# Attention in front of two feed-forward layers on one core: scores and softmax by half of the tokens with both head groups in one step, memory of a group apart from them, and first loads in longer runs

## What was changed

Attention is cut in two parts that move apart. The *memory* part (S_PHI to S_KMT) still goes by groups of four heads, two groups ahead. It keeps the scaled memory in kvm, now by one VectorE instruction over 128 partitions in place of two by VectorE and two by ScalarE, and ScalarE copies both transposes at once into kvT, one of two buffers a batch, rows 0 to 63 for the even group and 64 to 127 for the odd. The *softmax* part (S_Q0 to S_PT) goes by halves of 288 tokens, all eight heads of the batch, one half ahead: q of the half lies as q_sq with both groups, the scores are eight matmuls of 64x32 parts with 288 columns, one group's into each of two banks, and the scale 1/8 is put into the exp. A softmax part of 288 tokens is as large as one of a group before (128x576), and there are as many of them, 16; at the start there is one where there were two, and half 14 now has one. pT has two buffers in place of four, and `up1` waits for it at each half. The waits of the scores stand in `up1` of step 10, between its first and second group.

phi, k, v, q, p and kvT have homes of their own. phi and k are laid out by head, so that 768 and 1536 bytes lie together on both sides of a load (before 128 and 256), one transfer each for a group; v goes in four, q in 16 transfers of 36 KB for a half (8 of 72 KB for a group before). The moving operand of a memory matmul takes k and v, which now lie apart, as two runs of 65 words (`keys_values`). The next group's phi, k and v wait for kv_done of the group before, q for qT_made.

At the start, SyncE issues w1_in's first quarter behind q; the exp table is loaded by a small activation of its own ahead of the first stage; the first softmax's multiplication is VectorE's; and of the first two items the second goes to two accumulator banks.

The diff, cut to its core:

```diff
@@ TensorE
                     for j in range(CH):
                         for h in range(MAC):
                             lm = slice(h * M, (h + 1) * M)
-                            mm = nc.tensor.matmul(ps[lm, t.bank, 0:KVW], t.rows[0:ROWS, j, lm], t.kv[0:ROWS, j, h],
+                            mm = nc.tensor.matmul(ps[lm, t.bank, 0:2 * VW], t.rows[0:ROWS, h, j], keys_values(t, h, j),
                                                   start=(j == 0), stop=(j == CH - 1))
...
-                    pe.wait_ge(kmT_copied, g + 1)
-                    pe.wait_ge(qT_made, nth(g, 1))
-                    for b in range(2):
-                        for p in range(2):
-                            lm = slice(p * 2 * M, (p + 1) * 2 * M)
-                            mm = nc.tensor.matmul(ps[lm, t.bank + b, 0:HALF], t.kmT[:, lm],
-                                                  t.qT[:, p, b * HALF:(b + 1) * HALF], start=True, stop=True)
+            def scores_inputs(v, groups, items):
+                pe.wait_ge(kvT_made, groups)
+                if beyond(items):
+                    pe.wait_ge(w1_lo_made, 2 * items)
+                pe.wait_ge(qT_made, 2 * (v + 1))
+            def scores(buf):
+                for h in range(MAC):
+                    for gi in range(2):
+                        rows, lm = slice(gi * DH, (gi + 1) * DH), slice(h * M, (h + 1) * M)
+                        mm = nc.tensor.matmul(ps[lm, ATT + gi, 0:HALF], kvT[buf][rows, 0, lm], qT[rows, h],
+                                              start=True, stop=True)
+                mm.then_inc(scores_done, 1)
...
-                if f == 0 and parity == 0:
-                    pe.wait_ge(pT_lo_made, u + 2)
+                if f == 0:
+                    pe.wait_ge(pT_lo_made, u + 1)
...
                 for gi in range(2):
+                    if gi == 1 and S_SCORES in stages_at(u, f):
+                        scores_inputs(u + 1, u + AHEAD + 1 if S_KMT in stages_at(u, STEP_OF[S_KMT]) else GROUPS,
+                                      item_index(u, parity, 0 if parity else 3) + 1)
@@ keys and values of a memory matmul
+        def keys_values(t, h, j):
+            i = h * CH + j
+            apart = K_WORDS + i
+            return t.kv[0:ROWS, i * DH:i * DH + 2 * apart].rearrange("p (k c) -> p k c", k=2)[:, :, 0:VW]
@@ ScalarE, the start
-            for h in range(MAC):
-                act.dma_start(B_.rows[0:ROWS, :, h * M:(h + 1) * M], phi_d[:, 2 * h + 1]).then_inc(B_.phi_loaded, 16)
-            for h in range(MAC):
-                act.dma_start(B_.kv[0:ROWS, :, h, 0:DH], k_d[:, 2 * h + 1]).then_inc(B_.kv_loaded, 16)
-                act.dma_start(B_.kv[0:ROWS, :, h, DH:2 * DH], v_d[:, 2 * h + 1]).then_inc(B_.kv_loaded, 16)
...
+            act.dma_start(B_.rows[0:ROWS], phi_d[:, 0, 1]).then_inc(B_.phi_loaded, 16)
+            act.dma_start(B_.k[0:ROWS], k_d[:, 0, 1]).then_inc(B_.kv_loaded, 16)
+            for h in range(MAC):
+                act.dma_start(B_.v[0:ROWS, h, :, 0:DH], v_d[:, 0, 1, h]).then_inc(B_.kv_loaded, 16)
+            act.wait_ge(zeros_ready, 1)
+            nc.scalar.activation(g1[0][:, 0:1], one_half[:, 0:1], ACT.Exp)
@@ VectorE, the start
+            for stage in SOFTMAX[:-1]:
+                softmax(0, stage, 0)
+            turn_back(0, 0)
+            item_lo(0, 0, HID, 0)
+            low_part(0, 0)
+            item_lo(0, 0, HID, 1)
+            item(1, 1, ACC + 2)
@@ SyncE
-            def loads_behind(g, follower, gi):
-                sp.wait_ge(qT_made, nth(g, 1))
-                load_q(follower, gi, A)
-                sp.wait_ge(scores_done, g + 1)
-                load_kv(follower, gi, A)
-                sp.wait_ge(pT_made, g + 1)
-                load_phi(follower, gi, A)
+            def loads_behind(u, b, gi):
+                sp.wait_ge(kv_done, u + AHEAD + 1)
+                load_memory(b, gi)
+                sp.wait_ge(qT_made, 2 * (u + 2))
+                load_q(b + gi - 1, 1 - gi)
```

More of the change, by code:

```diff
@@ L99, in build @@
         pT_at = at
-        pT_hi = [place(f"pT_hi{i}", [S], F32R, at + i * PT_BYTES) for i in range(4)]
-        pT_lo = [place(f"pT_lo{i}", [S], F32R, at + i * PT_BYTES + S * 4) for i in range(4)]
-        pT_raw = [place(f"pT_raw{i}", [S], F32, at + i * PT_BYTES + S * 4) for i in range(4)]
+        pT_hi = [place(f"pT_hi{i}", [2, HALF], F32R, at + i * PT_BYTES) for i in range(2)]
+        pT_lo = [place(f"pT_lo{i}", [2, HALF], F32R, at + i * PT_BYTES + S * 4) for i in range(2)]
+        pT_raw = [place(f"pT_raw{i}", [S], F32, at + i * PT_BYTES + S * 4) for i in range(2)]
@@ L103, in build @@
+        q_sq = place("q_sq", [4, TBH, SQ], F32, a_q)
+        qT = place("qT", [4, HALF], F32, at + 2 * PT_BYTES)
+        p_sq = place("p_sq", [TB, M], F32, at + 2 * PT_BYTES + 2 * Q_BYTES)
+        kvT = [place(f"kvT{i}", [2, P], F32, at + 2 * PT_BYTES + 3 * Q_BYTES + i * 2 * P * 4) for i in range(2)]
+        assert 3 * Q_BYTES + 4 * P * 4 <= 2 * PT_BYTES
         at += 4 * PT_BYTES
         a0 = at
-        vT = place("vT", [P], F32, at)
         at += 2 * 4 * P * 4
-        small = ctx.enter_context(nc.sbuf_tensor("stats", [P, 3 + 4 * TB], F32))
@@ L114, in attention_set @@
             t.kvm = place("kvm" + tag, [6, DH], F32, at_kvm)
-            t.kmT = t.kvm[:, 4:6].rearrange("p a b -> p (a b)")
             t.row_max = t.kvm[0:ROWS, 4:6].rearrange("p a b -> p (a b)")
[L117 to L125, removed]
+            t.rows = place("rows" + tag, [MAC, CH, M], F32, at_rows)
@@ L126, in attention_set @@
+            t.kv = place("kv" + tag, [3 * K_WORDS], F32, at_kv)
+            t.k = t.kv[:, 0:MAC * CH * DH].rearrange("p (h j d) -> p h j d", h=MAC, j=CH)
+            t.k_end = t.kv[:, MAC * CH * DH:K_WORDS]
+            t.v = t.kv[:, K_WORDS:K_WORDS + MAC * CH * VW].rearrange("p (h j d) -> p h j d", h=MAC, j=CH)
             t.stats = stats
             t.phi_loaded, t.kv_loaded = sem("phi_loaded" + tag), sem("kv_loaded" + tag)
[L128 removed]
@@ L234, in build, with stages_at, batch_of @@
         STEP_OF = (0, 2, 3, 5, 6, 7, 8, 10, 11, 12, 14)
-        def stages_at(f):
-            return [stage for stage in STAGES if STEP_OF[stage] == f]
+        MEMORY, SOFTMAX = STAGES[:S_Q0], STAGES[S_Q0:]
+        def stages_at(u, f):
+            left = UNITS1 - 1 - u if isinstance(u, int) else AHEAD
+            return [stage for stage in STAGES if STEP_OF[stage] == f and left >= (2 if stage in MEMORY else 1)]
+        def batch_of(um):
+            return um % 4 // 2
         def items_in(u, parity):
@@ L370, in down1 @@
                     pe.wait_ge(w_out_ready, f + 1)
+                if f == 0 and not beyond(u):
+                    pe.wait_ge(w1_lo_made, 4)
                 pe.wait_ge(g_lo_made, u * FC + f + 1)
@@ L686, in half @@
                     step1(u, f)
-                    if attend:
-                        for stage in stages_at(f):
-                            attention(u + AHEAD, stage, A, (um + AHEAD) % 4)
+                    for stage in stages_at(u, f):
+                        if stage in MEMORY:
+                            memory(u + AHEAD, stage, A, um)
+                        else:
+                            softmax(u + 1, stage, (um + 1) % 2)
                     step1_lo(u, f)
```

415 lines of the change are left out of this document (198 added, 217 removed).

## What the kernel has to compute

```python
# q, k, v: (8, 8, 576, 64) f32; phi: (8, 8, 576, 32) f32; q, k scaled by 64, phi by 3.214
a = exp(phi - max(phi, axis=2));  a = a / (sum(a, axis=2) + 1e-9)        # over the 576 tokens
k_m = einsum('bhsm,bhsd->bhmd', a, k);  v_m = einsum('bhsm,bhsd->bhmd', a, v)
scores = (1 / sqrt(64)) * q @ k_m.T                                       # 576 x 32 a head
attn = exp(scores - max(scores, -1));  attn = attn / (sum(attn, -1) + 1e-9)
x = (attn @ v_m) as (4608 tokens, 512)
h = x @ w1_in;  g = where(h > 0, h, exp(min(h, 0)) - 1);  y = g @ w1_out  # 512 -> 2048 -> 512
h = y @ w2_in;  g = h * clip(h + 3, 0, 6) / 6;            out = g @ w2_out
```

## The kernel as it stood

| | us |
|---|---|
| median of 3 runs (lowest, highest) | 1558.96 (1556.24, 1559.11) |
| the profiled execution | 1558.29 |
| its span, first to last instruction | 1556.6 |
| busy in it: TensorE, VectorE, ScalarE, GpSimd | 1505.0, 666.6, 635.3, 128.2 |

### One profiled run, no edit

One profiled execution on the slowest core, in us unless ns is written; L12 is line 12 of the kernel. 1 busy time (PEld: TensorE's weight loads), 2 busy tenths in 40 slices (PEclk: granted clock), 3 DMA queues, 4 the chain that ended last, 5 costly groups with the idle time before them and its releaser, 6 DMA issues.

```text
span 1556.6 us, 24307 instructions
## 1 busy us (share of the span) xinstructions
PE 1505.0 (97%) x9552; PEld 1309.5 (84%) x9552; DVE 666.6 (43%) x1195; ACT 635.3 (41%) x1331; POOL 128.2 (8%) x99
## 2 busy tenths in 40 slices
PE   3699999999999999999999999999999999999999
PEld 2598989989898899989988888888888888888887
DVE  2666556555655556554532232323222232323222
ACT  1566555555555556555732222222222222222222
POOL 0230000000000000001821010101010010101000
PEclk9899999999999999999999999999999999999999
DMA  9533222223323222313220101010000101010000
GB/s 242 134 69 70 54 64 63 51 49 70 69 54 66 63 48 49 70 35 133 82 69 0 55 0 55 1 54 0 22 31 0 54 0 54 0 54 0 27 0 27
DMA packets 215976, 79.37 MB, mean 51 GB/s; under 512 B 190288, under 2 KB 198480, under 8 KB 215888
## 3 DMA queue, kind: packets, MB, share of 16 engines
q1 hardware_dynamic: 204048, 76.08, 19.4%
q10 hardware_dynamic: 11840, 2.07, 1.0%
HBM read 59.24 MB, written 18.87 MB: 50 GB/s over the span
## 4 chain that ended last, share of the span: by engine, by line
PE 86%; DVE 4%; ACT 4%; issue 2%; ACTq 2%; DMA 1%; SPq 1%; POOL 0%; DVEq 0%
PE ps L259 28%; PE ps L261 27%; PE ps L260 27%; PE ps L286 2%; DMA rows<-in_phi 1%; DVE g L654 1%; PE ps L301 1%; PE ps L312 1%; ACT g L503 1%; SPq L804 1%; ACT g L501 1%; DVE w_lo L646 1%; ACTq L566 1%; DVE g_lo L661 1%; ACT w_hi L483 0%
## 5 line engine op out<-in xcount | busy, mean ns | idle before, releaser
L259 PE MATMUL ps<-g_hi,w_out_lo 128*128 128x288 f32 x1024 | 313.0, 306 | 4.1 <-ACT y_sb L525 3.0
L261 PE MATMUL ps<-g_hi,w_out_hi 128*128 128x288 f32 x1024 | 301.6, 295 | 0.0
L260 PE MATMUL ps<-g_lo,w_out_hi 128*128 128x288 f32 x1024 | 301.5, 294 | 0.0
L667 DVE SCALAR_TENSOR_TENSOR g<-g,ps 128x512 f32<-128x512 f32 x144 | 99.2, 689 | 450.7 <-ACT g L515 450.7
L515 ACT ACTIVATE g<-ps,one_half 128x512 f32<-128x512 f32 x144 | 99.3, 690 | 465.7 <-PE ps L261 465.7
L259 PEld LDWEIGHTS ps<-g_hi,w_out_lo 128*128 128x128 f32 x1024 | 192.1, 188 | 42.1 <-issue 22.5
L259 PE MATMUL ps<-x_hi,w_in_lo 128*128 128x512 f32 x576 | 224.1, 389 | 0.0
L261 PE MATMUL ps<-x_hi,w_in_hi 128*128 128x512 f32 x576 | 224.1, 389 | 0.0
L260 PE MATMUL ps<-x_lo,w_in_hi 128*128 128x512 f32 x576 | 224.1, 389 | 0.0
L259 PE MATMUL ps<-w_out_hi,g_lo 128*128 128x512 f32 x576 | 224.1, 389 | 0.0
L260 PE MATMUL ps<-w_out_lo,g_hi 128*128 128x512 f32 x576 | 224.1, 389 | 0.0
(11 more groups left out here) (102 smaller groups left out, 1810.2 us busy)
## 6 DMA issues: line engine op xcount, KB each, us to landing
layer_out<-y_sb SPq DMA_DIRECT2D x16, 576.0 KB, 3.2
x_raw<-layer_out SPq DMA_DIRECT2D x9, 1024.0 KB, 6.8
kv<-in_k SPq DMA_DIRECT2D x60, 144.0 KB, 3.4
kv<-in_v SPq DMA_DIRECT2D x60, 144.0 KB, 3.5
q<-in_q SPq DMA_DIRECT2D x120, 72.0 KB, 2.3
w_in_raw<-in_moe_w_in SPq DMA_DIRECT2D x8, 1024.0 KB, 10.9
w_out_raw<-in_moe_w_out SPq DMA_DIRECT2D x8, 1024.0 KB, 6.5
out<-out_sb SPq DMA_DIRECT2D x8, 1024.0 KB, 5.1
```

Of the source, the lines that this page charges most:

```text
L259: nc.tensor.matmul(dst, a_lo, b_hi, start=first, stop=False)
L260: nc.tensor.matmul(dst, a_hi, b_lo, start=False, stop=False)
L261: return nc.tensor.matmul(dst, a_hi, b_hi, start=False, stop=last)
L667: nc.vector.scalar_tensor_tensor(g, g, 1.0, hid(f, BLOCK), ALU.min, ALU.mult).then_inc(turn_over, 1)
```

## Timing with the edit

New time over old: 0.9874, so faster.

The changed kernel takes 1538.55 us (median of four runs, 1538.14 to 1538.70) against 1557.87 (1556.24 to 1559.11): a ratio of 0.9874, with a 95% interval of 0.9859 to 0.9889. Forecast was 1535, in a range of 1527 to 1546. The profiled execution has a span of 1537.0 us, 19.6 less than before; the sum of the prediction said 23.4.

What follows compares the result with a forecast made beforehand. TensorE was taken to bound the first layer from 99 to 700 us, a chain of loads and small passes the start. Terms summed to -23.4 from the profiled 1558.3 us, giving 1535, range 1527 to 1546.

Steps and rivals of the forecast that it cites:

- first matmul of the first layer: Start: the first-layer matmuls were to begin at 31.2 in place of 51.5 us, 20.3 us sooner.
- stop for w_in's third quarter: Start: that quarter, at 35.4 + 0.6 in SyncE's queue, was wanted at 34.4: +1.5 us (0 to 5).
- lower clock: Start: TensorE's rise from the lower clock level may come later, costing +1 us (0 to 3).
- even scores, 7: Even halves: a scores block takes 0.65 us, 0.47 less than before; seven times, -3.3 us.
- odd scores, 7, with the 130th column: Odd halves: the wait moved into step 10 costs +0.7 us for seven; the memory matmuls' 130th column +0.2.
- 15th block: Half 14, which had none: a fifteenth scores block for the last half of tokens, +0.8 us.
- phi: Heads of halves: phi asked for some 30 us ahead ends VectorE's waits and TensorE's stops, -4 us (-3 to -6).
- The rival of the q transfers: Start: each q issue itself costs 1.5 us, q's last issue ends at 29, total 1543; chance 0.17.
- The two slow rivals: Memory matmuls slowed by two-run operands, 1561 us, chance 0.04; eight scores parts not running at once, 1582, chance 0.02.

## Looking back

### Why the prediction was nearly right, step by step

| term | predicted | measured | from |
|---|---|---|---|
| first matmul of the first layer | -20.3 | -19.0 | 51.51 to 32.52 |
| stop for w_in's third quarter | +1.5 | +5.3 | 5.32 in step 1 |
| lower clock | +1 | +0.3 | what is left of half 0, two opposite sizes (below) |
| even scores, 7 | -3.3 | -3.3 | 0.64 against 1.12 |
| odd scores, 7, with the 130th column | +0.9 | +1.3 | 47.23 against 47.05 |
| 15th block | +0.8 | +1.0 | 634.28 to the end, 902.7, against 901.5 from 655.08, less one odd half's 0.2 |
| phi | -4 | -5.3 | what is left: short intervals -7.05, of which 6 x 0.47 are scores; returns -1.04 |
| sum | -23.4 | -19.7 | span: -19.6 |

**The sign and most of the size** came from the start, as predicted. Its chain stood as described: six issues on ScalarE, exp at 10.6, scores at 23.0, the first matmul 9.5 us behind them (9.4 predicted). The measured start of the memory matmuls was 15.34 in place of 14.0. The step that failed there is "between 192 and 377 GB/s I take 350": pieces of 768 and 1536 bytes moved at 270. 1.77 MB then take 6.6 us and not 5.0, and 1.3 us went through to the end of the chain (32.52 against 31.2). Not all of that need be the rate: in six other runs with the same loads the memory matmuls started between 14.70 and 15.52, in five of them by 15.04. The Trainium skill ("DMA: Bandwidth & Descriptors", Specifications) gives 512 bytes as the least transfer for line rate. On this load that was not enough: k and phi stayed at 270 with the engines full, while 2048-byte pieces reached 393.

**The mis-sized term** is w_in's third quarter: 5.3 us in place of 1.5. This 3.8 is as much as the whole miss; the other differences cancel. The queue's order was followed rightly. The step that failed costed q by its bytes: "3.6 us at 164 GB/s, so it lies at about 18". In the trace q was bound by its issues. Its sixteen took 12.04 us, to 19.57, and from 16 us on the DMA was half idle (0.49). w_in's first quarter, forecast to land at about 21.5, came at 25.79, and the third, forecast for 36.0, at 40.33: about 4 us late both times. So the delay stood there already behind q, and from then on the queue went by bytes nearly as forecast. The third quarter was asked for at 33.68, but until then, and up to about 36.5, the DMA was full with what stood ahead of it (its share was over 1.0 in every microsecond from 23 to 43). From 34 to 36 us only pieces of 256 bytes went through, those of v (stretch with the DMA share and GB/s at its end, then the packets):

```profile
34.00:36.00 2.00, 1.01 (x5) 0.67 (x3) 0.75 (x2) 1.12 (x3) 0.00 (x0) 0.50 1.38 203
DMA packets 1637, 0.41 MB, mean 203 GB/s; under 512 B 1637, under 2 KB 1637, under 8 KB 1637
```

So v's 9.11 us of issues are the sign of a full DMA, not what held the quarter. In the kernel with phi late and short, group 2's phi has six issues and took 8.82 us in this place, the same four of v behind them only 2.89, and the third quarter was asked for at 34.21:

```profile
21.89 8.82 SPq L841 DMA_DIRECT2D rows<-in_phi  x6
31.28 2.89 SPq L845 DMA_DIRECT2D kv<-in_v  x4
34.21 2.06 SPq L849 DMA_DIRECT2D w_in_raw<-in_moe_w_in  x2
```

Asking for the quarter first took the stop away, which shows that its place in the queue decides; halving q's issues took 2.1 us of it.

**The clock**: from the first matmul to the first steady memory block it took 66.2 us against 61.0. Of the 5.2 more, 5.3 are the stop and -0.5 the even scores of half 0; 0.3 is left. That this is small is luck, for two sizes cancel in it. The granted clock was 0.50 until about 46.7 us. TensorE worked at this level for some 9 us, in two pieces around the stop, and before for some 5 (51.5 to 56.4). A 128x288 matmul takes 0.24 us from start to start there and 0.13 at the upper level, and about 26 of them ran so in place of 12 or 13: by an estimate from these numbers 1.5 to 2 us. Against it stands a stop for w_lo that the kernel before had in step 2 and the changed one does not, since VectorE catches up during the 5.32:

```profile
59.47 0.30 PE L272 MATMUL ps<-ident,kvm 96*128 96x96 f32 x1 [1.72 <-DVE w_lo L646]
```

With the third quarter asked for first the same stop is back, at 39.59. So the clock was under-priced, and w_in's stop is worth less than it shows: 3.6 us by the run.

**The rival of the q transfers** was half right. Each transfer was paid by itself, but at 0.75 us and not 1.5: the sixteen ended at 19.57 and not at 29. The last eight, once v was nearly through, took 3.96 us, 0.5 each. VectorE waited 0.29 us for q. What the rival missed is that the bill comes to whoever stands behind q: w_in's first two items waited 1.57 and 0.75 us, and the third quarter the rest. Two queues won 3.3 us back.

**The odd halves** went as reckoned, +0.18 each for +0.1. The idle time in step 10 was 0.63 us for the 0.7 forecast. The prediction took the wait for w's low part as given. It was worth 0.9 us a half, and one number in the plan of items removes it.

**phi** came out at -5.3 where -4 stood with -3 to -6 as bounds. But -5.3 is only what is left between two kernels that differ in more than phi. Undoing both parts of phi's change in the changed kernel costs 10 us in the medians, of which 8.8 lie in the twelve intervals (544.4 against 535.6) and about 1 at the start. So that the size held is in part luck, and what in the rest of the change takes the difference back is open. The mechanism was too narrow as well: asking early does cure the waits, but so do the longer pieces, and what asking early buys on top of them is 4 us in the medians, of which the profiled execution shows 2.8 at the two loop returns.

**The two slow rivals** were wrong: the memory matmuls took 1.55 us against 1.53, and the eight parts of the scores 0.64 in all. That is 0.38 under an item's 1.02, so 0.19 a pass for 224 columns less, as reckoned.

### What to carry to other kernels

Follow a DMA queue by its issues as well as its bytes: here many transfers of 36 KB ahead of a large one held it up by some 0.5 us each with the DMA half idle, and whoever was behind them paid. But look at the share of the DMA before blaming an issue: where it is full, long issues only show that the bytes ahead are not through. When two changes to one load come together (sooner, and in longer pieces), price each alone and both; here either cured the same wait. And when a wait is moved, ask first what it waits for: moving its producer one step gave 6.5 to 6.8 us where moving the wait gave 1.4, and both together no more than the producer alone.

### What the runs showed of the hardware that I had not expected

- One queue of 16 transfers of 36 KB in 128-byte pieces moved 80 GB/s; two queues, with w_in behind, 322 in the same stretch.
- How long an issue lasts depends on what is ahead of it more than on the transfer: four of v took 9.11 us at 24.52 with the DMA share at 1.05, 2.89 us behind six short transfers of phi, and 3.41 us in a steady half at 457.90.
- Pieces of 768 and 1536 bytes on two queues moved at 270 GB/s with the share at 1.10, and on one queue at 244 (32 to 33 us, share 1.10): nearer to the 205 of 256 bytes than to the 393 of 2048. The loads differ in partitions too (96, and 128 for the weights), which no run takes apart.
- In one execution a transfer of 288 KB that ended just ahead of a loop return went with 0.7 us more of standing and 3 us at nearly the lower clock. Why is open.
